# A three-block kernel on one core: the output division, the gates and the order of four engines changed

## The chip, the cores and the metric

The kernel runs on one core of one Trainium2 chip, in one launch. The time is device microseconds from the start of the program to its end; lower is better. The median of the two runs before is 338.87 us (336.84 and 340.9). One further execution was profiled.

## The reference

Three blocks follow one another, for 2 batches of 768 tokens. All data is fp32.

1. A recurrent attention with 8 heads of 40 columns. Per token, with `m` the running maximum of the log gates:

```
C = f_stab * C + i_stab * v k^T        n = f_stab * n + i_stab * k
h = C q                                denom = max(|n . q|, 1)
y = sigmoid(o_gate) * h / denom
```

2. A gated MLP with a spatial product: `h = relu(x @ w_in)` (320 to 1024 columns), split in `u` and `v`; `v` is normalised over its 512 columns (mean and variance), multiplied by a 768 x 768 spatial matrix, given a bias, multiplied with `u`, and projected to 320 columns.

3. A second MLP: `h = relu(x @ w_in2)`, a convolution of 3 taps along the sequence, `h * sigmoid(conv)`, projected to 320 columns.

## The kernel before, in words

The recurrence is computed in chunks of 128 tokens: 6 chunks a batch, 12 in all, numbered n = 0 to 11. Every fp32 product of the MLP blocks is split in high and low halves (a rounded copy made on ScalarE, the difference made on VectorE or GpSimd) and computed as three matmuls. Each engine has its own written-out list of work; they meet at semaphores only.

**The gates** (first 12 us): VectorE scans the log gates, TensorE turns the results, ScalarE takes the exponentials `gate_g` and `gate_w` (L639, L640). The row maxima `neg_m` are stored to memory, and read back for chunks 2 to 11, broadcast over the partitions, as `log_in`.

**One step n of the loop** (n = 1 to 11), in the order of each engine:

- TensorE: `scores(n)` (L446), `transpose_x(n-1)` (L482), `from_state(n)` (L454), `in_chunk(n, 0)` (L476), `hidden_v(n-1)` (L496), `in_chunk(n, 1)` (L476), `to_state(n+1)` (L465), `hidden_u` for half of a group of two chunks (L510).
- VectorE: `combine(n-1)` adds the two parts of the numerator (`numer`, L914), takes the denominator of 8 heads (`denom`, L918), forms `(1 + exp(-o)) * denom` for 320 columns (`both`, L922), inverts these 320 columns (L925) and multiplies (`x`, L928). Then `new_state(n)` (L891), `moments(n-2)` (L940 to L944), `weigh(n, 0)` (L902), `minus_mean(n-2)` (L948), `xt_low(n-1)` (L933, L935), `weigh_inter(n)` (L907), `weigh(n, 1)` (L902), `vn_low(n-2)` (L953), from n = 6 on `spatial_low` (L1029).
- ScalarE: `exp_log(n, 1)` (four exponentials, L652), `ut_relu(n-3)` (L669), from n = 5 `spatial_high` (L692), for n = 2, 3, 4 `open_gates` (`exp(-o)`, L633), `xt_high(n-1)` (L659, L660), `normalise(n-2)` (`z`, L675), `vn_high(n-2)` (L682), `exp_log(n+1, 0)`, `v_relus(n-1)` (L687).
- GpSimd: `deviation(n-2)` (`rstd`, L351), `mask_log(n+1)` (L345), `weigh_k(n+1)` (L328), `decay_state(n+1)` (L333), from n = 7 `spatial_low` (L356).
- SyncE issues all loads on one queue. k, q, v and `log_in` are loaded up to three chunks ahead into rings; a load waits until its buffer is free, and everything behind it in the queue waits too. `log_in(2)` is issued once the store of `neg_m` has landed (L271, L272).

What holds the order together: `in_chunk(n, g)` needs `weigh(n, g)`, which needs `scores(n)` and the exponentials, and for chunks 0 and 1 a mask made by GpSimd (`mask_first`, L339). `hidden_v(n-1)` needs `xt_low(n-1)`, which needs `xt_high(n-1)` and so `transpose_x(n-1)` and `combine(n-1)`. `to_state(n+1)` needs `weigh_k(n+1)`, and so the load of k.

**After the loop** come 16 `spatial` products (L524), four `project` (L537), 16 `hidden2` (L555) and 16 `project2` (L570) with the convolution between them. The change touches there only the order of the last four steps' small operations.

Of the kernel before, what the change touches and what calls it, by code (L numbers as in the profile page):

```python
# [11 lines left out]
NS = B * NC  # L12
# [40 lines left out]
def build_program(nc, qk, k, v, ig, fg, og, w_in, w_sp, b_sp, w_out, w_in2, conv, w_out2, neg_m, out):  # L53
# [59 lines left out]
    numer = a.put("numer", [128, H, DV], F32)  # L113
    both = a.put("both", [128, H, D], F32)
    x = a.put("x", [128, HD], F32)
# [4 lines left out]
    xt5 = [a.put(f"xt5{p}", [128, 2 * L], F32R) for p in range(2)]  # L120
    v_relu = a.put("v_relu", [128, FH], F32)
# [106 lines left out]
    def sync_program(sp):  # L228
# [23 lines left out]
        def load_log(n):  # L252
            if n >= EARLY + RING:
                sp.wait_ge(sem("exp_done"), 2 * (n - RING) + 2)
            sp.dma_start(log_in[n % RING][:, :, :].rearrange("p h t -> p (h t)"), neg_m[n:n + 1, :].to_broadcast([128, H * L])
                         ).then_inc(sem(f"ld_log{n % RING}"), 16)

        load_qk(0)
        load_k(0)
        load_v(0)  # L260
        for t in range(2):
            sp.dma_start(win_raw[:, t, :], w_in[t * 128:(t + 1) * 128, :]).then_inc(sem("ld_win"), 16)
        for row in (0, K5):
            sp.dma_start(win5_raw[row:row + K5, :], w_in[256:HD, :]).then_inc(sem("ld_win"), 16)
# [31 lines left out]
        for t in range(2):  # L296
            sp.dma_start(win2_raw[:, t, :], w_in2[t * 128:(t + 1) * 128, :]).then_inc(sem("ld_win2"), 16)
        for row in (0, K5):
            sp.dma_start(win25_raw[row:row + K5, :], w_in2[256:HD, :]).then_inc(sem("ld_win2"), 16)
        sp.wait_ge(sem("vn_ready"), NS)  # L300
# [9 lines left out]
    def gpsimd_program(pool):  # L310
# [42 lines left out]
        def spatial_low(c):  # L353
# [9 lines left out]
        weigh_k(1)  # L363
        decay_state(1)
        pool.wait_ge(sem("win_hi"), 3)
        pool.wait_ge(sem("dec_ready"), 1)
        pool.memset(win5_lo[LO:128, :].bitcast(F32), 0.0).then_inc(sem("pad_done"), 1)
        pool.wait_ge(sem("pad_done"), 1)
        pool.tensor_tensor(win_lo[:, 1, :], win_raw[:, 1, :], win_hi[:, 1, :].bitcast(F32), ALU.subtract
                           ).then_inc(sem("win_ready"), 1)  # L370
        for n in range(1, NS):
            if n < EARLY:
                mask_first(n, 0)
                mask_first(n, 1)
            if n > 1:
                deviation(n - 2)
            if EARLY <= n + 1 < NS:
                mask_log(n + 1)
            if gives_state(n + 1):
                weigh_k(n + 1)  # L380
                if has_state(n + 1):
                    decay_state(n + 1)
            if n > spatial_step(0):
                spatial_low(n - 1 - spatial_step(0))
        deviation(NS - 2)
# [20 lines left out]
    def tensor_program(pe):  # L406
# [174 lines left out]
        columns()  # L581
        pe.wait_ge(sem("cols_ready"), 4)
        in_chunk(0, 0)
# [45 lines left out]
    def scalar_program(act):  # L629
        def open_gates(i):  # L630
            act.wait_ge(sem(("ld_o0", "ld_o0b", "ld_o1", "ld_o1")[i]), (16, 16, 32, 32)[i])
            piece = og_b0[:, 3 * i:3 * i + 3, :] if i < 2 else og_b1[i - 2][:, :, :]
            act.activation(piece, piece, ACT.Exp, scale=-1.0).then_inc(sem("o_ready"), 1)  # L633

        act.wait_ge(sem("gate_const"), 5)
        act.activation(warm[0:R, 0:1], ones_r[:, 0:1], ACT.Exp)

# [34 lines left out]
        def normalise(n):  # L672
            act.wait_ge(sem("shift_ready"), n + 1)
            wait(act, sem("vn_ready"), n)
            act.activation(z[:, :], v_relu[:, :], ACT.Identity, bias=shift[:, 0:1], scale=rstd[:, 0:1]  # L675
                           ).then_inc(sem("z_ready"), 1)
# [7 lines left out]
        def v_relus(n):  # L684
            act.wait_ge(sem("vh_ready"), n + 1)
            wait(act, sem("z_ready"), n)
            act.activation(v_relu[:, :], p_v[:, :], ACT.Relu).then_inc(sem("v_relu_ready"), 1)  # L687

# [61 lines left out]
        exp_log(0, 0)  # L750
        for n in range(NS):
            exp_log(n, 1)
            if n == 0:
                open_gates(0)
                act.wait_ge(sem("ld_win"), 64)
                for dst, src in ((win_hi[:, 0, :], win_raw[:, 0, :]), (win_hi[:, 1, :], win_raw[:, 1, :]),
                                 (win5_hi[:, :], win5_raw[:, :])):
                    act.activation(dst, src, ACT.Copy).then_inc(sem("win_hi"), 1)
            if n > 2:
                ut_relu(group(n - 3), (n - 3) % 2)  # L760
# [12 lines left out]
            if n:  # L773
                v_relus(n - 1)
        normalise(NS - 2)
        ut_relu(group(NS - 3), 1)
        xt_high(NS - 1)
        vn_high(NS - 2)
        gt_high(0)
        gt_high(1)  # L780
# [46 lines left out]
    def vector_program(dve):  # L827
# [82 lines left out]
        def combine(n):  # L910
# [11 lines left out]
            dve.scalar_tensor_tensor(both[:, :, :], heads(o_gate(n)), 1.0, denom[:, :].unsqueeze(2).to_broadcast([128, H, D]),  # L922
                                     ALU.add, ALU.mult).then_inc(sem("both_done"), 1)
            dve.wait_ge(sem("both_done"), n + 1)
            dve.reciprocal(both[:, :, :], both[:, :, :]).then_inc(sem("both_turned"), 1)  # L925
            dve.wait_ge(sem("both_turned"), n + 1)
            wait(dve, sem("xt_raw"), n)
            dve.tensor_tensor(heads(x[:, :]), numer[:, :, 0:D], both[:, :, :], ALU.mult).then_inc(sem("x_ready"), 1)  # L928

# [103 lines left out]
        weigh(0, 1)  # L1033
        new_state(0)
        for n in range(1, NS):
# [22 lines left out]
        combine(NS - 1)  # L1058
        moments(NS - 2)
        minus_mean(NS - 2)  # L1060
        gate(0)
        xt_low(NS - 1)
        gt_low(0)
        vn_low(NS - 2)
        gate(1)
        gt_low(1)
# [105 lines left out]
```

## Time and profile before

| | |
|---|---|
| median of two runs | 338.87 us |
| the profiled execution | 338.64 us, span of the trace 336.8 us |
| TensorE matmul busy | 307.9 us, 91% |
| VectorE busy | 225.5 us, 67% |
| ScalarE busy | 155.0 us, 46% |
| GpSimd busy | 62.5 us, 19% |
| reciprocal of `both`, L925 | 25.8 us in 12 instructions |

The span of the trace is 1.8 us shorter than the time of the same execution; that difference lies outside the engines' work. The busy times are sums over stages with different limits. The first 156 us are the gates and the loop over chunks, the rest the two MLP blocks. A busy TensorE is not a TensorE at full clock: the profile gives the granted clock beside each stretch, 1.00 for 2.4 GHz and 0.50 for 1.2 GHz.

### The profile page before, as it was taken

Reading aid. Unit: us, or ns where it says so; the run is one execution under the profiler, and the core shown is the slowest. Engines: PE = TensorE matmul, PEld = TensorE weight load, DVE = VectorE, ACT = ScalarE, POOL = GpSimd, SP = SyncE. Lnnn points to the kernel's source line nnn. Section 1 sums busy time; section 2 is a strip of 40 time slices with the busy share of each in tenths; the row PEclk is TensorE's granted clock in tenths of the full one; section 3 lists DMA queues with packets and bytes.
Section 4 is the critical chain, followed back from the end, with each engine's and each line's share of the span. In section 5 each row is a group of like instructions: output and inputs, shape, how many; then the busy total and the mean of one; then the engine's idle time right before and its main releaser. Section 6 shows DMA issues by size and latency. Waiting matters only on the chain.

```text
span 336.8 us, 5223 instructions
## 1 busy us (share of the span) xinstructions
PE 307.9 (91%) x1987; PEld 289.0 (86%) x1987; DVE 225.5 (67%) x362; ACT 155.0 (46%) x312; POOL 62.5 (19%) x94
## 2 busy tenths in 40 slices
PE   7878798989898989989999998999989999999994
PEld 6766687978777878879999997999879999999994
DVE  3554957785997996895645374544646767687684
ACT  1372454474565545640413241121367565765653
POOL 2274303102314422310070000000950000000000
PEclk9955676795897895985999999999999999999999
DMA  7979665475434310000019000000000000030003
GB/s 207 234 201 343 208 187 158 133 217 157 109 86 134 93 64 2 0 0 2 0 23 299 24 2 0 0 2 0 0 2 0 3 0 0 2 117 2 0 1 119
DMA packets 12021, 26.36 MB, mean 78 GB/s; under 512 B 1500, under 2 KB 7164, under 8 KB 11996
## 3 DMA queue, kind: packets, MB, share of 16 engines
q1 hardware_dynamic: 11996, 26.02, 26.1%
q8 instruction: 16, 0.26, 0.4%
q14 instruction: 9, 0.07, 0.1%
HBM read 24.00 MB, written 2.02 MB: 77 GB/s over the span
## 4 chain that ended last, share of the span: by engine, by line
PE 61%; DVE 24%; issue 5%; DMA 3%; ACT 3%; SPq 1%; POOL 1%; ACTq 0%; DVEq 0%
PE bank L524 13%; PE bank L555 12%; PE bank L570 11%; PE bank L496 10%; PE bank L476 7%; DVE both L925 6%; PE bank L537 5%; DMA og_b<-og 3%; PE bank L510 2%; DVE decay L902 2%; DVE stats L940 2%; DVE both L922 1%; DVE numer L914 1%; DVE state L891 1%; DVE tap L995 1%
## 5 line engine op out<-in xcount | busy, mean ns | idle before, releaser
L476 PEld LDWEIGHTS bank<-v_aug,decay 128*128 128x128 f32 x192 | 34.5, 261 | 12.8 <-DVE decay L902 9.2
L476 PE MATMUL bank<-v_aug,decay 128*128 128x42 f32 x192 | 34.6, 346 | 9.2 <-DVE decay L902 7.5
L570 PE MATMUL bank<-wo_hi,hg_hi 128*128 128x320 f32 x96 | 29.8, 310 | 2.8 <-DVE hg_lo L1011 2.8
L524 PE MATMUL bank<-wsp_hi,vn_hi 128*128 128x384 f32 x96 | 32.2, 335 | 0.0
L524 PE MATMUL bank<-wsp_hi,vn_lo 128*128 128x384 f32 x96 | 32.1, 334 | 0.0
L524 PE MATMUL bank<-wsp_lo,vn_hi 128*128 128x384 f32 x96 | 32.1, 334 | 0.0
L652 ACT ACTIVATE decay<-log_in,cols 128x128 f32<-128x128 f32 x80 | 25.4, 389 | 12.0 <-PE bank L476 12.0
L570 PE MATMUL bank<-wo_lo,hg_hi 128*128 128x320 f32 x96 | 29.6, 309 | 0.0
L570 PE MATMUL bank<-wo_hi,hg_lo 128*128 128x320 f32 x96 | 29.6, 308 | 0.0
L995 DVE SCALAR_TENSOR_TENSOR tap<-h,conv_w,tap 128x768 f32<-128x768 f32 (+1 forms) x17 | 16.9, 996 | 17.8 <-ACT tap L729 17.6
L697 ACT ACTIVATE gt_hi<-gated_t 128x384 fp32r<-128x384 f32 x16 | 8.4, 525 | 40.2 <-DVE gated_t L966 40.2
L351 POOL TENSOR_TENSOR rstd<-var_eps,minus_half 128x1 f32<-128x1 f32 x12 | 6.6, 551 | 106.1 <-DVE var_eps L944 106.1
L925 DVE RECIPROCAL both<-both 128x320 f32<-128x320 f32 x12 | 25.8, 2153 | 0.4
L735 ACT ACTIVATE gate<-convd 128x768 f32<-128x768 f32 (+1 forms) x17 | 13.8, 809 | 21.7 <-DVE convd L999 21.7
L914 DVE TENSOR_TENSOR numer<-bank,mix 128x336 f32<-128x336 f32 x10 | 5.1, 508 | 25.2 <-PE bank L476 25.2
L555 PE MATMUL bank<-x_hi,win_hi 128*128 128x384 f32 x64 | 21.5, 336 | 0.4 <-ACT h L718 0.4
L555 PE MATMUL bank<-x_lo,win_hi 128*128 128x384 f32 x64 | 21.4, 335 | 0.0
L555 PE MATMUL bank<-x_hi,win_lo 128*128 128x384 f32 x64 | 21.4, 335 | 0.0
L675 ACT ACTIVATE z<-v_relu,shift,rstd 128x512 f32<-128x512 f32 x12 | 9.8, 813 | 25.0 <-DVE shift L948 25.0
L962 DVE TENSOR_TENSOR mixed<-bank,bias_sp 128x384 f32<-128x384 f32 x16 | 8.9, 556 | 17.9 <-PE bank L524 17.9
L570 PEld LDWEIGHTS bank<-wo_hi,hg_hi 128*128 128x128 f32 x96 | 18.0, 187 | 3.3 <-issue 3.3
L1006 DVE TENSOR_TENSOR hg<-h,gate 128x768 f32<-128x768 f32 (+1 forms) x17 | 15.9, 938 | 7.0 <-ACT gate L735 6.8
(156 smaller groups left out, 836.4 us busy)
## 6 DMA issues: line engine op xcount, KB each, us to landing
log_in<-neg_m SPq DMA_DIRECT2D x10, 512.0 KB, 5.2
qk<-qk SPq DMA_DIRECT2D x12, 416.0 KB
wsp_raw<-w_sp SPq DMA_DIRECT2D x6, 384.0 KB, 4.1
win_raw<-w_in SPq DMA_DIRECT2D x4, 512.0 KB, 5.5
v_aug<-v SPq DMA_DIRECT2D x12, 168.0 KB, 2.5
og_b<-og SPq DMA_DIRECT2D x4, 480.0 KB, 9.2
out<-y SPq DMA_DIRECT2D x12, 160.0 KB, 1.9
kw<-k SPq DMA_DIRECT2D x10, 160.0 KB, 4.2
```

The source lines that it names most:

```text
L476: op = pe.matmul(intra[:, h, :], decay[g][:, j * L:(j + 1) * L], v_aug[n % RING][:, h, :], start=True, stop=True)
L496: op = pe.matmul(p_v[:, :], lhs, rhs, start=(i == 0), stop=(i == len(products) - 1))
L524: op = pe.matmul(p_mix[m % 2][:, 0:NB], vs[:, b * NC + c, ds_], ws[:, c, ts], start=(i == 0), stop=(i == len(terms) - 1))
L537: op = pe.matmul(p_x[i % 2][0:w, 0:NB], ws[:, j, t * 128:t * 128 + w], g, start=(k_ == 0), stop=(k_ == len(terms) - 1))
L555: op = pe.matmul(p_h[blk][:, 0:NB], w, xx, start=(i == 0), stop=(i == len(terms) - 1))
L570: op = pe.matmul(p_y[c][:, 0:HD], g[t % 2][:, cs], w[:, t, :], start=(t == 0 and i == 0), stop=(t == KF - 1 and i == 2))
L652: op = act.activation(decay[g][:, j * L:(j + 1) * L], src, ACT.Exp, bias=cols[:, 2, r:r + 1])
L675: act.activation(z[:, :], v_relu[:, :], ACT.Identity, bias=shift[:, 0:1], scale=rstd[:, 0:1]).then_inc(sem("z_ready"), 1)
L735: act.activation(gate2[:, cs], convd[:, cs], ACT.Sigmoid).then_inc(sem("gate_ready"), 1)
L925: dve.reciprocal(both[:, :, :], both[:, :, :]).then_inc(sem("both_turned"), 1)
L995: dve.scalar_tensor_tensor(tap01[:, cs], h2[t % 2][:, moved(cs, 1)], cw[:, t, 1:2], tap0[:, cs], ALU.mult, ALU.add).then_inc(sem("tap01_do ...
L1006: dve.tensor_tensor(hg[:, cs], h2[e % 2][:, moved(cs, 1)], gate2[:, cs], ALU.mult).then_inc(sem("hg_done"), 1)
```

## The change

- **Division.** `combine` inverts the 8 denominators (`rdenom`) instead of 320 columns, multiplies the numerator by them in place (`ratio`), and then multiplies by the gate. The step that formed `both` is gone. The gates now hold `sigmoid(o)` instead of `exp(-o)`.
- **Gates.** `open_gates` uses ScalarE's Sigmoid. `open_gates(0)` stands ahead of the first exponential; the other three stay in steps 2, 3 and 4. A warm-up of Sigmoid and one of Exp stand around the first.
- **Normalisation.** `v_relu` has two buffers. `minus_mean`, `normalise`, `vn_high` and `vn_low` work on chunk n-3 instead of n-2; `moments(n-2)` moves behind `weigh(n, 1)`, and `minus_mean(n-3)` stands right behind `combine(n-1)`.
- **GpSimd.** The low half of the second tile of `w_in` moves to VectorE (`first_low(1)`); the masks of chunk 1 come ahead of the step loop; in each step the order is `decay_state(n+1)`, `weigh_k(n+1)`, `mask_log(n+1)`, `spatial_low`, `deviation(n-2)`.
- **Start.** The first three gate chunks are loaded right behind the log gates, and k of chunk 1 ahead of `w_in`; each tile of `w_in` has a semaphore of its own; ScalarE makes the high halves of `w_in` before the exponentials of chunk 1 instead of between others; TensorE runs four small matmuls where it waited for `cols_ready`.

```diff
+        sp.dma_start(og_b0[:, 0:3, :], og[:, 0:3, :]).then_inc(sem("ld_o0"), 16)
         load_qk(0)
         load_k(0)
         load_v(0)
+        load_k(1)
         for t in range(2):
-            sp.dma_start(win_raw[:, t, :], ...).then_inc(sem("ld_win"), 16)
+            sp.dma_start(win_raw[:, t, :], ...).then_inc(sem(f"ld_win{t}"), 16)
+        load_qk(1)
         for row in (0, K5):
...
-        load_qk(1)
-        sp.dma_start(og_b0[:, 0:3, :], og[:, 0:3, :]).then_inc(sem("ld_o0"), 16)
-        load_k(1)
         load_v(1)
# GpSimd
+        mask_first(1, 0)
+        mask_first(1, 1)
         pool.wait_ge(sem("win_hi"), 3)
...
-        pool.tensor_tensor(win_lo[:, 1, :], win_raw[:, 1, :], win_hi[:, 1, :].bitcast(F32), ALU.subtract)
         for n in range(1, NS):
-            if n < EARLY:
-                mask_first(n, 0)
-                mask_first(n, 1)
+            if gives_state(n + 1):
+                if has_state(n + 1):
+                    decay_state(n + 1)
+                weigh_k(n + 1)
+            if n + 1 < NS:
+                mask_log(n + 1)
+            if n > spatial_step(0):
+                spatial_low(n - 1 - spatial_step(0))
             if n > 1:
                 deviation(n - 2)
...
# ScalarE
-            act.activation(piece, piece, ACT.Exp, scale=-1.0).then_inc(sem("o_ready"), 1)
+            act.activation(piece, piece, ACT.Sigmoid).then_inc(sem("o_ready"), 1)
...
-        act.activation(warm[0:R, 0:1], ones_r[:, 0:1], ACT.Exp)
+        act.activation(warm[0:R, 0:1], ones_r[:, 0:1], ACT.Sigmoid)
+        open_gates(0)
+        act.activation(warm[0:R, 1:2], ones_r[:, 0:1], ACT.Exp)
...
-            if n:
-                xt_high(n - 1)
-            if n > 1:
-                normalise(n - 2)
-                vn_high(n - 2)
+            xt_high(n - 1)
+            if n > 2:
+                normalise(n - 3)
+                vn_high(n - 3)
+                ut_relu(group(n - 3), (n - 3) % 2)
             if n + 1 < NS:
                 exp_log(n + 1, 0)
...
# VectorE, combine
-            dve.scalar_tensor_tensor(both, o_gate, 1.0, denom (broadcast to 320 columns), ADD, MULT)
-            dve.reciprocal(both[:, :, :], both[:, :, :])
-            dve.tensor_tensor(x, numer[:, :, 0:D], both, MULT)
+            dve.reciprocal(rdenom[:, :], denom[:, :])
+            dve.tensor_tensor(ratio, ratio, rdenom (broadcast to 320 columns), MULT)
+            dve.tensor_tensor(x, ratio, o_gate, MULT)
# VectorE, loop
             combine(n - 1)
+            if n > 2:
+                minus_mean(n - 3)
             if gives_state(n):
                 new_state(n)
-            if n > 1:
-                moments(n - 2)
             if n == 1:
-                first_low(0)
+                first_low(1)
             weigh(n, 0)
-            if n > 1:
-                minus_mean(n - 2)
             xt_low(n - 1)
...
             weigh(n, 1)
             if n > 1:
-                vn_low(n - 2)
+                moments(n - 2)
+            if n > 2:
+                vn_low(n - 3)
```

## Rows read from the trace of the kernel before

**Rows 1.** Busy time by stretch, ten steps: span, busy (x count), clock, DMA, GB/s

```profile
33.60:155.96 122.36, 109.23 (x775) 97.41 (x775) 97.44 (x171) 62.12 (x150) 30.01 (x38) 0.78 0.37 107
```

**Rows 2.** Busy time by stretch, TensorE alone, single steps and a slow spell

```profile
33.60:46.90 13.30, 10.78 (x71) 0.62 0.65 194
...
118.71:132.25 13.54, 12.08 (x87) 0.73 0.07 20
...
125.20:135.00 9.80, 9.80 (x50) 0.50 0.01 2
```

**Rows 3.** Waits of TensorE up to 160 us: total, times, longest

```profile
PE bank L476 <- DVE decay L902: 7.5, 8, 2.8
PE bank L482 <- DVE x L928: 6.0, 7, 2.5
```

**Rows 4.** Timeline of step 9, VectorE and GpSimd: start, length, engine, line

```profile
118.71 0.51 DVE L914 TENSOR_TENSOR numer<-bank,mix 128x336 f32<-128x336 f32 x1 [0.28 <-PE bank L476]
...
119.98 2.15 DVE L925 RECIPROCAL both<-both 128x320 f32<-128x320 f32 x1
...
122.17 0.49 DVE L928 TENSOR_TENSOR x<-numer,both 128x320 f32<-128x320 f32 x1
...
123.28 0.69 DVE L940 BATCH_NORM_STATS2 stats<-v_relu 128x6 f32<-128x512 f32 x1
...
124.41 0.69 DVE L902 TENSOR_TENSOR decay<-bank,decay 128x512 f32<-128x512 f32 x1
...
124.97 1.10 POOL L345 TENSOR_SCALAR_AFFINE_SELECT log_in<-log_in 128x1024 f32<-128x1024 f32 x1
...
125.05 1.03 DVE L948 SCALAR_TENSOR_TENSOR shift<-mv,rstd 128x1 f32<-128x1 f32 x1
```

**Rows 5.** Timeline of TensorE in a stretch at full clock

```profile
111.74 1.16 PE L446 MATMUL bank<-qk 40*128 40x128 f32 x16
...
112.83 0.55 PE L482 MATMUL bank<-ident,x 128*128 128x128 f32 x3
...
114.12 1.09 PE L476 MATMUL bank<-v_aug,decay 128*128 128x42 f32 x8
...
115.73 0.50 PE L496 MATMUL bank<-win_hi,xt_hi 128*128 128x512 f32 x1 [0.53 <-DVE xt L935]
...
118.60 0.51 PE L465 MATMUL bank<-v_aug,kw 128*40 128x42 f32 x16
...
121.13 1.16 PE L446 MATMUL bank<-qk 40*128 40x128 f32 x16
```

**Rows 6.** Groups of instructions by line: busy, mean ns, idle before

```profile
L918 DVE SCALAR_TENSOR_TENSOR denom<-numer 128x8 f32<-128x8 f32 x12 | 2.1, 173 | 0.4
...
L633 ACT ACTIVATE og_b<-og_b 128x960 f32<-128x960 f32 x4 | 4.0, 994 | 4.9 <-DMA og_b<-og 4.9
```

**Rows 7.** Timeline of ScalarE: exponentials of a step, the table load at Sigmoid

```profile
118.77 1.28 ACT L652 ACTIVATE decay<-log_in,cols 128x128 f32<-128x128 f32 x4 [0.28 <-PE bank L476]
...
246.15 1.28 ACT L735 ACT_TABLE_LOAD   x1
247.44 0.84 ACT L735 ACTIVATE gate<-convd 128x768 f32<-128x768 f32 x1
```

**Rows 8.** Timeline of the start, ScalarE, GpSimd and TensorE

```profile
9.02 0.31 ACT L639 ACTIVATE gate_g<-gate_glog 96x128 f32<-96x128 f32 x1 [6.72 <-DVE gate_wlog L866]
...
21.96 3.42 POOL L369 TENSOR_TENSOR win_lo<-win_raw,win_hi 128x1024 fp32r<-128x1024 f32 x1
...
26.75 1.93 PE L476 MATMUL bank<-v_aug,decay 128*128 128x42 f32 x8 [2.81 <-DVE decay L902]
...
31.64 0.74 POOL L328 TENSOR_TENSOR kw<-kw,cols 128x320 f32<-128x320 f32 x1 [4.03 <-DMA kw<-k]
```

**Rows 9.** DMA issues of the first 8 us: count, KB each, us to landing

```profile
v_aug<-v SPq DMA_DIRECT2D x1, 168.0 KB, 10.9
...
kw<-k SPq DMA_DIRECT2D x1, 160.0 KB, 4.0
```

More of the change, by code:

```diff
@@ L113, in build_program @@
     numer = a.put("numer", [128, H, DV], F32)
-    both = a.put("both", [128, H, D], F32)
+    ratio = numer[:, :, 0:D]
     x = a.put("x", [128, HD], F32)
@@ L120, in build_program @@
     xt5 = [a.put(f"xt5{p}", [128, 2 * L], F32R) for p in range(2)]
-    v_relu = a.put("v_relu", [128, FH], F32)
+    v_relu = [a.put(f"v_relu{p}", [128, FH], F32) for p in range(2)]
     z = a.put("z", [128, FH], F32)
@@ L126, in build_program @@
     denom = a.put("denom", [128, H], F32)
+    rdenom = a.put("rdenom", [128, H], F32)
     stats = a.put("stats", [128, 6], F32)
@@ L260, in sync_program @@
         load_v(0)
+        load_k(1)
         for t in range(2):
-            sp.dma_start(win_raw[:, t, :], w_in[t * 128:(t + 1) * 128, :]).then_inc(sem("ld_win"), 16)
+            sp.dma_start(win_raw[:, t, :], w_in[t * 128:(t + 1) * 128, :]).then_inc(sem(f"ld_win{t}"), 16)
+        load_qk(1)
         for row in (0, K5):
-            sp.dma_start(win5_raw[row:row + K5, :], w_in[256:HD, :]).then_inc(sem("ld_win"), 16)
-        load_qk(1)
-        sp.dma_start(og_b0[:, 0:3, :], og[:, 0:3, :]).then_inc(sem("ld_o0"), 16)
-        load_k(1)
+            sp.dma_start(win5_raw[row:row + K5, :], w_in[256:HD, :]).then_inc(sem("ld_win2"), 16)
         load_v(1)
@@ L296, in sync_program @@
         for t in range(2):
-            sp.dma_start(win2_raw[:, t, :], w_in2[t * 128:(t + 1) * 128, :]).then_inc(sem("ld_win2"), 16)
+            sp.dma_start(win2_raw[:, t, :], w_in2[t * 128:(t + 1) * 128, :]).then_inc(sem("ld_second"), 16)
         for row in (0, K5):
-            sp.dma_start(win25_raw[row:row + K5, :], w_in2[256:HD, :]).then_inc(sem("ld_win2"), 16)
+            sp.dma_start(win25_raw[row:row + K5, :], w_in2[256:HD, :]).then_inc(sem("ld_second"), 16)
         sp.wait_ge(sem("vn_ready"), NS)
@@ L364, in gpsimd_program @@
         decay_state(1)
+        mask_first(1, 0)
+        mask_first(1, 1)
         pool.wait_ge(sem("win_hi"), 3)
[L366 to L370, printed above, removed]
-        for n in range(1, NS):
-            if n < EARLY:
-                mask_first(n, 0)
-                mask_first(n, 1)
+        pool.wait_ge(sem("masked"), 4)
+        pool.memset(win5_lo[LO:128, :].bitcast(F32), 0.0).then_inc(sem("win_ready"), 1)
+        pool.wait_ge(sem("win_ready"), 1)
+        for n in range(1, NS):
+            if gives_state(n + 1):
[6 more added lines that the diff above has]
+                spatial_low(n - 1 - spatial_step(0))
             if n > 1:
                 deviation(n - 2)
[L377 to L384, printed above, removed]
         deviation(NS - 2)
@@ L581, in tensor_program @@
         columns()
-        pe.wait_ge(sem("cols_ready"), 4)
+        keep_warm(4)
         in_chunk(0, 0)
@@ L674, in normalise @@
             wait(act, sem("vn_ready"), n)
-            act.activation(z[:, :], v_relu[:, :], ACT.Identity, bias=shift[:, 0:1], scale=rstd[:, 0:1]
+            act.activation(z[:, :], v_relu[n % 2][:, :], ACT.Identity, bias=shift[:, 0:1], scale=rstd[:, 0:1]
                            ).then_inc(sem("z_ready"), 1)
@@ L685, in v_relus @@
             act.wait_ge(sem("vh_ready"), n + 1)
-            wait(act, sem("z_ready"), n)
-            act.activation(v_relu[:, :], p_v[:, :], ACT.Relu).then_inc(sem("v_relu_ready"), 1)
+            wait(act, sem("z_ready"), n - 1)
+            act.activation(v_relu[n % 2][:, :], p_v[:, :], ACT.Relu).then_inc(sem("v_relu_ready"), 1)
         def spatial_high(c, blk):
@@ L750, in scalar_program @@
         exp_log(0, 0)
-        for n in range(NS):
-            exp_log(n, 1)
[L753 to L760, printed above, removed]
+        exp_log(0, 1)
+        for t, (dst, src) in enumerate(((win_hi[:, 0, :], win_raw[:, 0, :]), (win_hi[:, 1, :], win_raw[:, 1, :]),
+                                        (win5_hi[:, :], win5_raw[:, :]))):
+            act.wait_ge(sem(f"ld_win{t}"), 16 if t < 2 else 32)
+            act.activation(dst, src, ACT.Copy).then_inc(sem("win_hi"), 1)
+        exp_log(1, 0)
+        for n in range(1, NS):
+            exp_log(n, 1)
             if spatial_step(0) <= n < spatial_step(NC):
@@ L919, in combine @@
             dve.wait_ge(sem("denom_done"), n + 1)
+            dve.reciprocal(rdenom[:, :], denom[:, :]).then_inc(sem("denom_turned"), 1)
+            dve.wait_ge(sem("denom_turned"), n + 1)
+            dve.tensor_tensor(ratio, ratio, rdenom[:, :].unsqueeze(2).to_broadcast([128, H, D]), ALU.mult
+                              ).then_inc(sem("ratio_done"), 1)
+            dve.wait_ge(sem("ratio_done"), n + 1)
             if n % 3 == 0:
                 dve.wait_ge(sem("o_ready"), n // 3 + 1)
[L922 to L926, printed above, removed]
             wait(dve, sem("xt_raw"), n)
-            dve.tensor_tensor(heads(x[:, :]), numer[:, :, 0:D], both[:, :, :], ALU.mult).then_inc(sem("x_ready"), 1)
+            dve.tensor_tensor(heads(x[:, :]), ratio, heads(o_gate(n)), ALU.mult).then_inc(sem("x_ready"), 1)
         def xt_low(n):
@@ L1058, in vector_program @@
         combine(NS - 1)
+        minus_mean(NS - 3)
         moments(NS - 2)
-        minus_mean(NS - 2)
         gate(0)
         xt_low(NS - 1)
+        vn_low(NS - 3)
+        minus_mean(NS - 2)
         gt_low(0)
+        gate(1)
         vn_low(NS - 2)
-        gate(1)
         gt_low(1)
```

21 lines of the change are left out of this document (12 added, 9 removed).

## The prediction

> **What bounds the kernel now.** I read the busy time by stretch first, then the waits of TensorE, then the timeline of single steps. From the end of step 1 to the end of step 11, ten steps take 122.36 us, 12.2 each [rows 1]. TensorE is busy 109.23 us of them, so only 13.1 us are idle; but its mean clock is 0.78. The reader is to see both halves of the loss: waiting, and work done at 1.2 instead of 2.4 GHz. The spell from 125.20 to 135.00 runs at 0.50 although TensorE never rests in it [rows 2]: it came on behind waits for `x` and for `weigh`, and stayed. I counted six such spells of 7 to 10 us in the ten steps. A step with a long one takes 13.54 us [rows 2], the average 12.2.
>
> The waits are VectorE's: `in_chunk` waits 7.5 us in all for `weigh`, the transposes 6.0 for `x` [rows 3]. One step shows why [rows 4]. From `numer` at 118.71 VectorE needs 3.95 us to the end of `x` (122.17 + 0.49), 2.15 of them the reciprocal of 320 columns. `new_state` follows, then `moments` takes 1.13 us (123.28 to 124.41), and only then comes `weigh(n, 0)`. Behind it `minus_mean`, one column wide, takes 1.03 us and ends with GpSimd's mask (124.97 + 1.10).
>
> What can TensorE do at full clock without waits? [Rows 5]: scores 1.09 us (to 112.83), transposes and `from_state` 1.29 (to 114.12), `in_chunk(n, 0)` 1.0, `hidden_v` and `in_chunk(n, 1)` 2.87 (115.73 to 118.60), `to_state` and `hidden_u` 2.53 (to 121.13). Sum 8.8 us. That is the floor of a step.
>
> **The change, part by part.**
>
> *Division.* Gone: the 320-column reciprocal (2.15 us [rows 4]) and the step before it; new: 8 columns, and one multiplication of the kind of `x`, 0.49. No row has a reciprocal of 8 columns. It lies between 0.17 us (another operation on 128x8 [rows 6]) and 2.15 (if the length hung on nothing but the operation). I take 0.25 with its handover, since the width is that of the first row. `combine`: 0.75 to the end of the denominator, 0.25, 0.52, 0.49, together 2.0 instead of 3.95: 1.95 less, in every step.
>
> *Moments and mean.* 1.13 us of `moments` leave the path ahead of `weigh(n, 0)`; `minus_mean` enters it at about 0.15, its operands long ready, and its 1.03 behind `weigh` goes.
>
> *A step after.* With `numer` at 0: `x` done at 2.0, `minus_mean` 2.15, `new_state` 2.8. TensorE ends `to_state`, `hidden_u` (2.53) and scores (1.09) at about 3.5, so `weigh(n, 0)` ends at 4.2. Transposes and `from_state` end at 4.8: `in_chunk(n, 0)` no longer waits. The transposes end near 4.0, `xt_high` and `xt_low` take 1.3, 5.3; TensorE asks for it at 5.8. `weigh(n, 1)` ends at 6.5, asked for at 7.7. `moments`, `vn_low` and `spatial_low` fill 6.5 to 8.7, when `numer` is due: covered, but with nothing to spare. Late next would be `numer`, with 1.5 us of slack to `x`. VectorE's busy time falls from 9.7 us a step [rows 1] to about 6.9. TensorE becomes the bound at 8.8; for small misfits I take 9.1.
>
> *Ports.* `minus_mean` ended with the mask of GpSimd [rows 4], and the two new multiplications come while GpSimd has only `deviation` left, since `decay_state(n+1)` waits for `new_state(n)`, behind them. So I add nothing. By the Trainium skill (GPSIMD Engine Reference, Specifications), VectorE instructions with two inputs in SBUF contend with GpSimd; `ratio` and `x` are of that kind, and if GpSimd's work met one of them in each step as it met `shift`, with 0.9 us lost, the sum would be 8 us higher; that `shift` ended with the mask agrees with the rule.
>
> *Gates.* `open_gates` 1 to 3 now stand between exponentials, so a table load goes ahead of each and of the exponentials behind it: six loads of 1.28 us, the next activation 0.01 us after the load [rows 7]. A step of ScalarE, 6.2 us on average [rows 1], becomes about 9.2 in steps 2, 3 and 4 with the gate's 0.99 [rows 6]: over the 8.8 by 0.4, 1 us in all. The bound from the other side is nothing, where TensorE is slower there anyway. The Trainium skill (ScalarE: Activation LUTs, What ACT_TABLE_LOAD costs) has some 1.38 us of drain beside the 1.28 us, 2.66 for each switch; by that the three steps would take about 9 us more and not 1. The trace shows no such drain at the one switch it has.
>
> *First loads.* og (480 KB) goes ahead of qk, k and v. k landed at 2.19 + 4.0 = 6.2 us [rows 9]; at the 250 KB/us of these loads everything moves by 1.9, so qk lands by 8.0 at the latest, where its scores began at 7.7: 0 to 0.3 us, I take 0. The gate lands at about 6.3; sigmoid 1.0 and table load 1.28 end at 8.6, `gate_g` runs at 9.02 [rows 8]: hidden by 0.4. v of chunk 1 stays last, at 17.9 (issue at 7.01, 10.9 us to landing [rows 9]), and holds `to_state(1)` and all behind it on TensorE, and the store of `neg_m` in the same queue. So nothing is won before 18.3. Loads of the later ring keep their times.
>
> *Steps 1 and 2.* GpSimd loses 3.42 us of `win_lo` (VectorE does it in 1.2, in waiting time), and its masks come first. `in_chunk(1, 0)` waited 2.81 us until 26.75 [rows 8]; it now starts at about 23.4, and step 1 ends near 30.2 instead of 33.6. But k of chunk 2 lands at 31.64 [rows 8], so `to_state(2)` cannot run before 32.4, against 33.5: 1.1 won. Now `mask_log(2)` is queued behind `weigh_k(2)` and ends at 33.5 instead of 27.6; the exponentials of chunk 2 follow at 33.5 and 35.4 (1.28 each [rows 7]), after them the load and the gate, so `xt_high(1)` runs at 39.0 and `hidden_v(1)` at about 40.4 instead of 41.8. Step 2 ends near 45.3, before 46.9 [rows 2]: 1.6 won.
>
> *Clock.* Without the waits the falls should be rarer, not gone: step 2 is still slow and waits. I take two spells in place of six. A spell like that of [rows 2] does half the work of its 9.8 us: 4.9 at most, 4 for a shorter one; two cost 8. Bounds: none, and as many as now.
>
> **Sum**, against the profiled execution: 338.64 us, a span of 336.8 and 1.8 around it; it lies 0.2 below the median of the runs. Steps 3 to 11 take 109.1 us now (122.36 - 13.30 [rows 1, 2]); after: 9 x 9.1 = 82, table loads 1, clock 8, 91. That is 18 less. Step 2: 1.6. The last `hidden_u` behind the loop ran in a slow spell: 1.5. Everything behind is TensorE at full clock and stays. 338.6 - 21 = **317 us**. With no spell and 8.8 a step it is 306, with four spells 325.
>
> **Rivals.**
>
> 1. *The clock keeps falling.* TensorE's narrow matmuls (42 columns behind weight loads of 128) would pull it down without waits too. For: the spell of [rows 2] lasts through unbroken work. Against: it began behind waits each time. If 45% of the time stays slow as now, 83 us of steps become 104: 5 + 1.6 + 1.5 less, about 331 (326 to 336). Chance 0.17.
> 2. *Table switches dearer.* ScalarE drains at each switch, twice the 1.28 of the row: steps 2 to 4 then hang on ScalarE at about 11.7 us, 8 us more: 325. Chance 0.07.
> 3. *The reciprocal is not shortened* (2.15 us at any width), so that the division doesn't do what it says. VectorE's chain is then 10.6 us a step instead of 8.7, 9 x 1.6 = 14 more: 331. Chance 0.03.
> 4. *Slower: GpSimd's new order.* `mask_log(n+1)` is now behind `decay_state` and `weigh_k(n+1)`, which waits for a load; it waited 4.03 us once [rows 8]. The chain k, mask, exponentials, `weigh` has about 4 us of slack in a step. If k came later than that in every step, the excess would count in full: from 2.4 us of excess the gain is gone, at 3.2 the time is 346. Against: DMA moves 107 GB/s in these steps, at a share of 0.37 [rows 1]. Chance 0.04.
>
> **Numbers.** The forecast (306 to 325) has 0.64, the rivals 0.31, and 0.05 is for what I don't see. A measurement of this kernel can tell 2%, 6.8 us, from no change: faster is below 332.1, slower above 345.6. Faster: 0.64, and 0.07, and two thirds of rivals 1 and 3: 0.84; slower 0.05; within 2% 0.11. The range reaches over the forecast and half of rival 1: 305 to 331.
>
> **What would show it.** Right: `rdenom` under 0.3 us; steps of 9 us with TensorE over 95% busy and clock near 1; wait of L902 and of `x` near zero; ScalarE with 9 table loads of 1.28. Wrong: slow spells in every other step; ScalarE idle behind its loads; TensorE waiting for `xt` or for `numer`, which would make VectorE the bound; GpSimd's mask late behind k beyond step 2. An end of step 2 later than 46.9 would refute the start.

## The result, and the profile after

The changed kernel takes 304.32 us (median of 11 runs, 302.11 to 305.86) against 337.51 us for the kernel before (10 runs): a ratio of 0.903, 95% interval 0.899 to 0.907. The forecast of 317 us had the direction, and its range of 305 to 331 us ends 0.7 us above the measured median: the gain is half as large again as the one forecast (33.2 us between the medians, 21.9 forecast). Medians are taken over all runs; the ratios and their intervals leave out the slow runs, those more than 1.5% above the fastest of their kernel. The profiled execution took 302.53 us, 36.1 less than the one before.

The page of the changed kernel, busy times (share, instructions), and the busy tenths of TensorE and its granted clock in 40 slices:

```profile
PE 282.9 (94%) x1995; PEld 268.8 (90%) x1995; DVE 195.2 (65%) x363; ACT 162.3 (54%) x320; POOL 64.2 (21%) x93
...
PE   7897789999999999999999799999799999999994
...
PEclk9697759999999999999999999999999999999999
```

TensorE does the same matmuls but for 8 instructions more, and is busy 25 us less, while its idle time falls by 11.6 us: work that ran at a low clock now runs at full clock. Where it lies is seen by stretch (span, then busy time of TensorE, its weight loads, VectorE, ScalarE, GpSimd, then clock, DMA share and GB/s). The changed kernel, step 2 and then steps 3 to 11:

```profile
31.23:44.97 13.74, 10.90 (x71) 9.73 (x73) 7.16 (x15) 8.80 (x19) 5.08 (x6) 0.63 0.83 230
44.97:120.95 75.98, 75.59 (x709) 69.24 (x710) 62.27 (x154) 59.20 (x140) 30.53 (x34) 1.00 0.47 138
```

The kernel before, steps 3 to 11:

```profile
46.90:155.96 109.06, 98.45 (x708) 87.84 (x709) 88.03 (x154) 56.20 (x136) 26.99 (x34) 0.80 0.33 96
```

Nine steps fall from 109.06 to 75.98 us, 33.1 us less. TensorE rests 0.4 us in them instead of 10.6, and its clock is 1.00 throughout. Step 2 ends 1.9 us earlier, and what follows step 11 is 1.6 us shorter (179.2 instead of 180.8 us), since `hidden_u` behind the loop no longer runs in a slow spell. 33.1 + 1.9 + 1.6 = 36.6 us, the whole difference of the spans. The waits of TensorE in those nine steps, which answer to [rows 3], are down to one line:

```profile
PE bank L474 <- DVE decay L902: 0.4, 1, 0.4
```

The timeline of step 10 of the changed kernel (start, length, engine, line) answers to [rows 4]:

```profile
104.34 1.09 POOL L346 TENSOR_SCALAR_AFFINE_SELECT log_in<-log_in 128x1024 f32<-128x1024 f32 x1
104.38 0.51 DVE L914 TENSOR_TENSOR numer<-bank,mix 128x336 f32<-128x336 f32 x1
...
104.92 0.53 DVE L918 SCALAR_TENSOR_TENSOR denom<-numer 128x8 f32<-128x8 f32 x1
105.40 1.02 POOL L357 TENSOR_TENSOR wsp_lo<-wsp_raw,wsp_hi 128x384 fp32r<-128x384 f32 x1
105.49 0.20 DVE L920 RECIPROCAL rdenom<-denom 128x8 f32<-128x8 f32 x1
...
105.73 1.04 DVE L922 TENSOR_TENSOR numer<-numer,rdenom 128x320 f32<-128x320 f32 x1
106.80 0.49 DVE L928 TENSOR_TENSOR x<-numer,og_b 128x320 f32<-128x320 f32 x1
106.81 1.16 PE L444 MATMUL bank<-qk 40*128 40x128 f32 x16
107.21 0.15 DVE L948 SCALAR_TENSOR_TENSOR shift<-mv,rstd 128x1 f32<-128x1 f32 x1
...
107.91 0.55 PE L480 MATMUL bank<-ident,x 128*128 128x128 f32 x3
...
108.09 0.69 DVE L902 TENSOR_TENSOR decay<-bank,decay 128x512 f32<-128x512 f32 x1
...
112.94 0.51 DVE L914 TENSOR_TENSOR numer<-bank,mix 128x336 f32<-128x336 f32 x1
```

The step is 8.56 us (104.38 to 112.94). The reciprocal takes 0.20 us, `shift` 0.15 instead of 1.03. `x` ends at 107.29 and the transposes ask for it at 107.91: the division is covered, with 0.6 us to spare. The reader should also see what the prediction did not expect: GpSimd's mask and `wsp_lo` lie over `denom` and `ratio`, which take 0.53 and 1.04 us instead of 0.17 and 0.49. This is so only beside the borders of the batches. Chunk 11 gives no state, so step 10 has no `decay_state` that would hold GpSimd back. In step 9, as in steps 3 and 6 to 8, there is one:

```profile
95.81 0.51 DVE L914 TENSOR_TENSOR numer<-bank,mix 128x336 f32<-128x336 f32 x1
...
96.36 0.17 DVE L918 SCALAR_TENSOR_TENSOR denom<-numer 128x8 f32<-128x8 f32 x1
...
96.80 0.50 DVE L922 TENSOR_TENSOR numer<-numer,rdenom 128x320 f32<-128x320 f32 x1
...
97.33 0.49 DVE L928 TENSOR_TENSOR x<-numer,og_b 128x320 f32<-128x320 f32 x1
...
98.56 0.75 POOL L334 TENSOR_TENSOR state_dec<-state,dec 104x336 f32<-104x336 f32 x1 [2.75 <-DVE state L891]
...
99.95 1.09 POOL L346 TENSOR_SCALAR_AFFINE_SELECT log_in<-log_in 128x1024 f32<-128x1024 f32 x1
```

There `x` ends 2.01 us after the start of `numer`, and the mask comes behind it.

The start is the place where the change at first costs time. TensorE and ScalarE at the start of the changed kernel:

```profile
8.86 1.58 PE L444 MATMUL bank<-qk 40*128 40x128 f32 x16 [1.53 <-DMA qk<-qk]
...
10.36 3.78 PE L427 MATMUL bank<-gate_negM,ident 96*128 96x128 f32 x16
...
12.47 1.14 ACT L653 ACTIVATE decay<-bank,cols 128x128 f32<-128x128 f32 x4 [3.07 <-PE bank L427]
...
16.33 1.09 PE L474 MATMUL bank<-v_aug,decay 128*128 128x42 f32 x8
...
20.66 0.51 PE L463 MATMUL bank<-v_aug,kw 128*40 128x42 f32 x16
...
32.14 0.73 POOL L329 TENSOR_TENSOR kw<-kw,cols 128x320 f32<-128x320 f32 x1 [7.49 <-DMA kw<-k]
```

The first scores wait 1.53 us for qk, which now stands behind the gates in the queue; the clock falls at 9.5 us, 0.6 us behind that wait, the 16 matmuls of L427 take 3.78 us, and the first exponentials come 2.5 us later than before. `to_state(1)` runs at 20.66; in the kernel before it ran at 18.32. By the start of step 2 the changed kernel is ahead again, at 31.23 against 33.60 us.

### The profile page after: what moved, and what is told of

Its sections match the earlier page's. It is cut to its first block, busy times and chain, and to the rows that moved or that the text cites. A ratio compares the mean times of both kernels' runs of the same rounds, so it can differ in the third digit from the quotient of the medians.

```text
span 300.2 us, 5245 instructions
## 1 busy us (share of the span) xinstructions
PE 282.9 (94%) x1995; PEld 268.8 (90%) x1995; DVE 195.2 (65%) x363; ACT 162.3 (54%) x320; POOL 64.2 (21%) x93
## 4 chain that ended last, share of the span: by engine, by line
PE 78%; DVE 8%; ACT 5%; issue 4%; DMA 2%; POOL 1%; SPq 0%; POOLq 0%; DVEq 0%; ACTq 0%
PE bank L523 15%; PE bank L554 13%; PE bank L569 12%; PE bank L509 8%; PE bank L495 8%; PE bank L474 6%; PE bank L536 6%; PE bank L444 4%; PE bank L452 2%; DMA qk<-qk 2%; PE bank L427 2%; PE bank L480 1%; ACT decay L653 1%; DVE tap L995 1%; PE bank L463 1%
## 5 line engine op out<-in xcount | busy, mean ns | idle before, releaser
L474 PEld LDWEIGHTS bank<-v_aug,decay 128*128 128x128 f32 x192 | 25.0, 197 | 2.9 <-DVE decay L902 2.0
L474 PE MATMUL bank<-v_aug,decay 128*128 128x42 f32 x192 | 25.1, 282 | 1.5 <-DVE decay L902 1.5
L736 ACT ACTIVATE gate<-convd 128x768 f32<-128x768 f32 (+1 forms) x17 | 13.8, 809 | 22.0 <-DVE convd L999 21.9
L902 DVE TENSOR_TENSOR decay<-bank,decay 128x512 f32<-128x512 f32 x24 | 16.5, 686 | 8.5 <-PE bank L444 7.1
L352 POOL TENSOR_TENSOR rstd<-var_eps,minus_half 128x1 f32<-128x1 f32 x12 | 10.0, 833 | 49.0 <-DVE var_eps L944 49.0
L719 ACT ACTIVATE h<-bank 128x384 f32<-128x384 f32 x32 | 15.3, 483 | 7.4 <-PE bank L554 7.4
L523 PEld LDWEIGHTS bank<-wsp_hi,vn_hi 128*128 128x128 f32 x96 | 18.0, 188 | 0.1
```

Of the source, the lines that this page charges most:

```text
L474: op = pe.matmul(intra[:, h, :], decay[g][:, j * L:(j + 1) * L], v_aug[n % RING][:, h, :], start=True, stop=True)
L523: op = pe.matmul(p_mix[m % 2][:, 0:NB], vs[:, b * NC + c, ds_], ws[:, c, ts], start=(i == 0), stop=(i == len(terms) - 1))
L719: act.activation(h2[t % 2][:, 1 + blk * NB:1 + (blk + 1) * NB], p_h[blk][:, 0:NB], ACT.Relu).then_inc(sem("relu_done"), 1)
L902: dve.tensor_tensor(decay[g][:, :], p_s[g][:, :, :].rearrange("p h t -> p (h t)"), decay[g][:, :], ALU.mult).then_inc(sem("weights_ready"), 1)
```

## The experiments

Times are medians. Each ratio is to the kernel before, run on the same chip beside it. The edits are given in short; `...` stands for code left out.

**The division alone on the kernel before** (`b_div`).

```diff
-  both = (o_gate + 1) * denom; reciprocal(both, 320 columns); x = numer * both
+  rdenom = reciprocal(denom, 8 columns); ratio = numer * rdenom; x = ratio * o_gate
-  act.activation(piece, piece, ACT.Exp, scale=-1.0)
+  act.activation(piece, piece, ACT.Sigmoid)
```

> The kernel before with the division alone changed: 8 denominators inverted, the gates as sigmoids in their old places, nothing else. Theory A (VectorE's chain was the cause, and the waits it made brought the slow clock with them): combine takes 2.0 us instead of 3.95, weigh(n, 0) ends at 4.6 of a step, xt_low about 0.6 us late behind minus_mean, so 9.4 us a step and one or two slow spells left: 315 to 321 us. Rival B (the reciprocal was hidden behind hidden_u and scores, and moving the moments did it): 330 us or more.

Measured: 307.12 us, ratio 0.904 (0.897 to 0.912). Steps 3 to 11 of its trace, the waits of TensorE in them, and VectorE and GpSimd in step 9:

```profile
42.63:124.02 81.39, 77.07 (x709) 69.69 (x710) 70.58 (x155) 60.91 (x140) 27.04 (x34) 1.00 0.44 129
```

```profile
PE bank L497 <- DVE xt L936: 3.8, 8, 0.9
PE bank L477 <- DVE decay L903: 0.4, 1, 0.4
```

```profile
100.16 0.69 DVE L941 BATCH_NORM_STATS2 stats<-v_relu 128x6 f32<-128x512 f32 x1
...
101.29 0.69 DVE L903 TENSOR_TENSOR decay<-bank,decay 128x512 f32<-128x512 f32 x1
101.86 1.10 POOL L346 TENSOR_SCALAR_AFFINE_SELECT log_in<-log_in 128x1024 f32<-128x1024 f32 x1
101.93 1.04 DVE L949 SCALAR_TENSOR_TENSOR shift<-mv,rstd 128x1 f32<-128x1 f32 x1
102.89 0.41 DVE L934 TENSOR_TENSOR xt_lo<-bank,xt_hi 128x256 fp32r<-128x256 f32 x1
```

Rival B falls: the reciprocal was not hidden. Nearly all of the gain comes with the division: 0.904 and the changed kernel's 0.903 are not told apart. Its steps are longer than those of the changed kernel (81.39 against 75.98 us for nine), but its step 2 ends 2.3 us earlier, at 42.63. The wait for `xt` behind `minus_mean` is where theory A put it, and with it a step takes 9.04 us on average. But theory A's slow spells did not come: with a wait in eight of nine steps, of 0.2 to 0.9 us, the clock stays at 1.00, and the time is 8 us below theory A's range.

**The normalisation alone on the kernel before** (`b_norm`), with GpSimd's `deviation` last.

```diff
             combine(n - 1)
+            minus_mean(n - 3)
             new_state(n)
-            moments(n - 2)
             weigh(n, 0)
-            minus_mean(n - 2)
...
             weigh(n, 1)
-            vn_low(n - 2)
+            moments(n - 2)
+            vn_low(n - 3)
```

> The kernel before with the normalisation alone moved one step later (two v_relu buffers, moments behind weigh(n, 1), minus_mean behind combine, deviation last on GpSimd), the division of 320 columns kept. Theory A: weigh(n, 0) ends at 5.5 of a step where TensorE asks at 4.8, 9.5 us a step, some slow spells left: 316 to 323 us. Rival B (moments are what matters): 310 or less. Rival C (only the shorter division matters): 332 or more.

Measured: 326.05 us, ratio 0.963 (0.956 to 0.969). Steps 3 to 11, and waits:

```profile
46.78:144.95 98.17, 92.04 (x709) 82.65 (x710) 79.33 (x154) 55.90 (x136) 28.84 (x32) 0.83 0.36 107
```

```profile
PE bank L482 <- DVE x L930: 5.3, 6, 1.4
PE bank L476 <- DVE decay L904: 0.8, 1, 0.8
```

Something over a third of the gain, and 3 us slower than theory A expected: I had left out that `x` itself, at 3.95 us, is late for the transposes. The slow spells stay, the clock is 0.83. Rivals B and C both fall.

**The old division put back into the changed kernel** (`a_olddiv`).

```diff
-  rdenom = reciprocal(denom); ratio = numer * rdenom; x = ratio * o_gate
+  both = (o_gate + 1) * denom; reciprocal(both); x = numer * both
-  act.activation(piece, piece, ACT.Sigmoid)
+  act.activation(piece, piece, ACT.Exp, scale=-1.0)
```

> The changed kernel with the old division put back (both, its reciprocal of 320 columns, exp gates), all else as changed. Theory A: 1.95 us more in VectorE's chain, of which 0.7 to 0.9 reach TensorE in each of nine steps: 310 to 316 us, more if slow spells come back. Rival B (division covered): 304 to 306 us.

Measured: 320.02 us (314.56 to 325.50), ratio 0.935 (0.923 to 0.947). Its runs spread over 11 us, and the profiled one is among the longer. The slow spells are back in it: 0.91 over steps 3 to 11, with waits for `x` of up to 1.9 us.

```profile
46.85:139.53 92.68, 84.75 (x709) 76.05 (x710) 79.56 (x155) 54.68 (x136) 30.64 (x34) 0.91 0.38 113
```

```profile
PE bank L480 <- DVE x L928: 7.1, 9, 1.9
```

Rival B falls. What the old division costs in the whole is 11 us by the ratios (0.935 against 0.903, with 7 to 15 inside this run's interval) and 16 us by the medians. The ratios do not tell it from the 6 to 12 us that theory A gave to lateness alone; that spells come back and add to it is seen in the trace, where nine steps take 92.68 us, 16.7 more than in the changed kernel.

**Filler matmuls in the kernel before** (`b_fill`), where TensorE waited. Nothing is removed; only work is added.

```diff
             scores(n)
+            filler(2)
             transpose_x(n - 1)
             from_state(n)
+            filler(4)
             in_chunk(n, 0)
+            if n > 1:
+                wait(pe, sem("v_relu_ready"), n - 1)
+                filler(2)
             hidden_v(n - 1)
```

> The kernel before with filler matmuls (128x128 identity, results overwritten) put where TensorE waited: 2 before the transposes, 4 before in_chunk(n, 0), 2 before hidden_v. Only the clock can gain. Theory A (the waits bring the slow spells): the clock of the ten steps rises from 0.78 to over 0.95, a step takes 11.0 us as VectorE sets it, 325 to 330 us. Rival D (the narrow matmuls pull the clock down, waits or not): spells as before and the fillers added, 338 to 342 us.

Measured: 324.87 us, ratio 0.956 (0.946 to 0.966). Steps 3 to 11 by stretch, and the fillers in them by line:

```profile
44.08:142.11 98.03, 95.74 (x853) 86.61 (x854) 88.08 (x154) 56.24 (x136) 27.02 (x34) 1.00 0.36 107
```

```profile
L413 PE MATMUL bank<-ident 128*128 128x128 f32 x144 | 22.4, 288 | 0.0
```

This is the cleanest run of the study. VectorE's list is untouched (88.08 us busy against 88.03), TensorE does 144 instructions more, and nine steps are 11.0 us shorter, because the clock is 1.00. Most of its steps take 11.03 us, VectorE's chain. The other executions bear it out: the mean clock of the whole kernel is 0.956 to 1.000 in the four with fillers and 0.888 to 0.929 in the seven without. So the waits brought the slow spells, and rival D falls. By these traces, of the 33.1 us that the change takes from these steps, 11.0 can be had by the clock alone; the other 22.1 come with the shorter chain.

**Moments put back ahead of `weigh`** (`a_mom`).

```diff
             new_state(n)
+            moments(n - 2)
             weigh(n, 0)
...
             weigh(n, 1)
-            moments(n - 2)
```

> The changed kernel with moments(n-2) put back ahead of weigh(n, 0), all else as changed. Theory A (the step is TensorE's 8.55 us, and after the short division VectorE has slack ahead of weigh): moments' 1.13 us fit in the wait for scores; weigh ends at 4.6 where TensorE asks at 4.8: 303 to 306 us. Rival E (each us on VectorE's list counts): steps of 9.1 us or more as with the division alone, 308 us or more.

Measured: 303.43 us, ratio 0.903 (0.898 to 0.909), as the changed kernel. Steps 3 to 11:

```profile
45.63:122.58 76.95, 75.71 (x709) 69.22 (x710) 63.57 (x155) 59.30 (x140) 27.84 (x34) 1.00 0.47 136
```

1.13 us on VectorE ahead of `weigh` cost 1.0 us in nine steps, 0.1 a step. With the short division, moving `moments` is worth next to nothing. Rival E falls: what the steps of `b_div` lack is not `moments`. That it is `minus_mean` behind `weigh`, held by GpSimd's mask (101.86 and 101.93 in the lines of `b_div`), is read from the wait for `xt` behind it; no run moves `minus_mean` alone.

**Late first gate loads** (`a_oglate`).

```diff
-        sp.dma_start(og_b0[:, 0:3, :], ...)   # ahead of load_qk(0)
         ...
         load_qk(1)
+        sp.dma_start(og_b0[:, 0:3, :], ...)
...
-        open_gates(0)                          # ahead of the first exponentials
+        open_gates(0)                          # between the second and third tile of w_in
```

> The changed kernel with the first gate chunks loaded behind qk of chunk 1 again and opened by ScalarE between the second and third tile of w_in; the sigmoid stays. Theory F (og ahead of qk delays the first scores, the exponentials and the clock of the start): the first in_chunk runs near 12.7 us instead of 16.3; step 2 ends 1 to 2 us earlier than 44.97, held by k of chunk 2: 302 to 304 us. Rival G (the start is hidden by the loads anyway): 304 to 306 us.

Measured: 302.35 us, ratio 0.900 (0.894 to 0.906). The start of its trace:

```profile
7.25 1.16 PE L444 MATMUL bank<-qk 40*128 40x128 f32 x16
8.34 2.05 PE L427 MATMUL bank<-gate_negM,ident 96*128 96x128 f32 x16
12.27 1.09 PE L474 MATMUL bank<-v_aug,decay 128*128 128x42 f32 x8 [0.60 <-DVE decay L902]
```

The first `in_chunk` is 4.1 us earlier, as theory F has it, and step 2 ends at 43.97 against 44.97. The time differs from that of the changed kernel by less than the intervals tell apart: the mechanism is shown, its worth in the whole is not.

**Gates without table loads** (`a_tanh`): tanh lies in the table of Exp, and its trace shows none of the six loads.

```diff
-  act.activation(piece, piece, ACT.Sigmoid)
+  act.activation(piece, piece, ACT.Tanh, scale=0.5)
-  ratio = ratio * rdenom; x = ratio * o_gate
+  ratio = (ratio * 0.5) * rdenom; x = (o_gate + 1) * ratio
```

> The changed kernel with sigmoid(o) formed as (1 + tanh(o / 2)) / 2, Tanh being in the same table as Exp: no table loads between exponentials, the same number of VectorE instructions. My term for the loads was 1 us. Theory A: step 2 loses its wait of 1.1 us for xt_high and little else, 302 to 304 us. Rival H (the loads cost more, by drains): 300 or less.

Measured: 302.34 us, ratio 0.899 (0.892 to 0.906). Against the changed kernel, too, this is inside the intervals. Rival H's 300 us or less lies just below the interval (0.892 of 337.5 us is 301). The medians put the six table loads at 1 to 2 us; the intervals leave room for nothing up to some 4 us.

**Three changes at the start together** (`a_best1`): tanh, late gates, and on GpSimd

```diff
+            if n == 1:
+                mask_log(2)
             ... decay_state(n + 1); weigh_k(n + 1)
-            mask_log(n + 1)
+            if 1 < n < NS - 1:
+                mask_log(n + 1)
```

> The changed kernel with three things: tanh for the gates, the first gate chunks loaded late, and mask_log(2) ahead of weigh_k(2) on GpSimd in step 1 only. Theory A: all three act on the first 45 us, step 2 ends near 41 instead of 45, steps 3 to 11 stay at 8.5: 299 to 301 us. Rival G (k of chunk 2 holds the start whatever is done): 303 to 305 us.

Measured: 300.48 us (299.88 to 303.46), ratio 0.896 (0.889 to 0.903). The median lies in theory A's range, but the interval reaches into rival G's. Its profiled run, the longest of the four, ends step 2 at 44.85 and not at 41, so theory A's step 2 is not shown: a slow spell lies over all of it.

```profile
25.00:48.00 23.00, 20.79 (x113) 18.45 (x113) 10.85 (x26) 8.64 (x22) 4.21 (x7) 0.50 0.86 269
```

**The changed kernel again, k of chunk 2 early, and fillers at the start** (`a_same`, `a_best2`, `a_best3`). The last two are built on `a_best1`, with its three changes.

```diff
         load_log(2)
+        load_k(state_chunk(2))        # a_best2 and a_best3
         load_qk(2)
...
             from_state(n)
+            if n < 3: filler(4)       # a_best3 only
             in_chunk(n, 0)
+            if n == 1: pe.wait_ge(sem("exp_done"), 2 * EARLY); filler(3)      # a_best3 only
             hidden_v(n - 1)
```

> The changed kernel as it is, for comparison on the same chip: 303 to 305 us, ratio to the kernel before 0.90.

> The run with tanh gates, late first gate chunks and mask_log(2) first, and k of chunk 2 loaded right behind the first log_in instead of behind three log_in and three gate loads. Theory I (what is left at the start is the load of k behind the gates' loads): to_state(2) follows in_chunk(1, 1) at once, 1.1 us won, 298.5 to 300 us. Rival J (the start is set by where the slow spell falls, not by k): 300 to 301 us, as without it.

> The same, and filler matmuls in steps 1 and 2 where TensorE waited: 4 before in_chunk(n, 0), 3 before hidden_v(0). Theory J (the slow spell of the start, 24 us in the trace of the run with three changes, comes on behind these waits): it shrinks or goes, 296 to 298 us. Rival I (only the load of k counts): the fillers add up to 1 us in step 2, 299 to 301 us.

Measured: 303.29 us, ratio 0.904 (0.897 to 0.911), for the changed kernel; 296.69 us (292.69 to 297.27) with k early, where no interval was given, the quotient of the medians being 0.881; 294.48 us (292.75 to 300.76), ratio 0.874 (0.867 to 0.881), with the fillers. The slow spell of the start and the whole of step 2 in the profiled run of `a_best2`, then the slow spell in that of `a_best3`:

```profile
24.50:38.00 13.50, 13.50 (x72) 12.00 (x71) 5.89 (x15) 4.29 (x12) 3.11 (x5) 0.50 1.03 323
28.00:39.13 11.13, 11.13 (x71) 9.99 (x73) 5.89 (x15) 3.33 (x10) 3.06 (x4) 0.55 1.01 295
```

```profile
15.50:24.90 9.40, 9.40 (x65) 8.83 (x64) 7.39 (x14) 3.96 (x12) 5.89 (x6) 0.50 0.72 215
```

The medians of `a_best2` and `a_best3` lie below every range that was expected of them. By the quotients (0.881 against 0.896 for `a_best1`) k early is worth about 5 us, more than the 1.1 us of its wait. In the trace of `a_best2` TensorE does not rest in step 2 (busy 11.13 of 11.13 us), though it still waits three times in step 1, and the spell is 13.5 us instead of the 23 in that of `a_best1`. So `to_state(2)` follows at once, as theory I has it; that the shorter spell comes from the missing wait is argued from one trace of each. Whether the fillers add to it is not settled, since the runs overlap. The version with all five changes is 3% faster than the changed kernel on the same chip, with intervals that don't touch (0.867 to 0.881 against 0.897 to 0.911).

## Why the prediction was right and where it was wrong

**The bound and the mechanism: right.** VectorE's chain made the waits and the waits made the slow spells. `b_div`, `b_norm` and `b_fill` each show one link of it. What failed is the size of what follows when the waits go: the term for the clock first, and the length of a step.

**Division: right.** 0.25 us was taken for the 8-column reciprocal; it takes 0.20. `combine` was put at 2.0 us and takes 2.01 in step 9. `b_div` gives 0.904 of the time with that step alone.

**Moments and mean: the parts mis-sized against each other.** Of the 0.6 us a step between `b_div` (9.04 us) and the changed kernel (8.44), `moments` off the path is worth 0.1 (`a_mom`, 8.55). The other 0.5 go to `minus_mean` off the path behind `weigh`, less what the table loads make: in `b_div` steps 3 and 4, which have them, take 9.66 us, where steps 7 to 10 take 9.1. The working had the reason: with `x` at 2.0 us, `weigh` waits for scores until 3.5 anyway.

**The step after: mis-sized.** I summed the floor to 8.8 us from [rows 5] and took 9.1 for misfits. Full steps take 8.56 or 8.57, and TensorE never shows the misfits. The average over steps 3 to 11 is 8.44, since steps 5, 6 and 11, at the borders of the batches, lack `from_state` or `to_state` and take 8.00, 8.43 and 8.01. 82 us were forecast for nine steps, 76.0 measured: 6 us.

**Clock: the step that failed.** Two slow spells, 8 us, were put into steps 3 to 11. There is none, and the term measured 0; the last spell of the loop ends at 43.5 us, before step 2 does. The working had let the waits go and kept a third of their spells without a place for them. `b_div` shows how far that was off: even waits of 0.2 to 0.9 us in eight of nine steps bring none. Rival 1, that the narrow matmuls pull the clock down by themselves, is refuted by 76 us at 1.00. (Its price was also too low by its own terms: 83 us of which 45% of the time stays at half clock make 83 / 0.775 = 107 us, not 104.)

**Table loads: 1 us forecast, 0.1 seen in steps 3 to 11.** The 9.2 us that the working gives to ScalarE's step is not the sum of the figures it names (6.2, twice 1.28 and 0.99 make 9.8). ScalarE is busy 7.96 us in step 3 and 8.62 in step 4; TensorE waits for it in neither, and step 4 takes 8.71 us where it takes 8.57 in `a_tanh`. In step 2 they make `xt_high` late. ScalarE there:

```profile
35.86 1.27 ACT L653 ACTIVATE decay<-log_in,cols 128x128 f32<-128x128 f32 x4
37.15 1.28 ACT L632 ACT_TABLE_LOAD   x1
38.44 1.00 ACT L632 ACTIVATE og_b<-og_b 128x960 f32<-128x960 f32 x1
39.35 0.37 ACT L660 ACTIVATE xt_hi<-bank 128x256 fp32r<-128x256 f32 x1
```

The exponentials end at 37.13, the load starts at 37.15 and the gate at 38.44: 1.28 us and nothing beside it, so rival 2 falls. The Trainium skill (ScalarE: Activation LUTs, What ACT_TABLE_LOAD costs) adds about 1.38 us of drain to each switch; the trace has no room for it, and the measurement decides.

**Ports: right in five steps of nine, and right in the sum.** I let the new multiplications run beside `deviation` only, as `decay_state` holds GpSimd until `new_state`. That holds in steps 3 and 6 to 9, where `ratio` takes 0.49 to 0.50 us. In steps 4, 5, 10 and 11 no `decay_state` stands ahead, and GpSimd's mask or `wsp_lo` lies over `denom` or `ratio`; in step 10 they lose 0.9 us together. The slack to the transposes pays it. The Trainium skill (GPSIMD Engine Reference, Specifications) says that VectorE instructions with two inputs in SBUF contend with GpSimd, and the trace agrees: 1.04 us for `ratio` beside `wsp_lo` in step 10, 0.50 alone in step 9.

**First loads: wrong.** I took 0, with 0.3 us as the most. qk came 1.5 us late, and the clock fell behind that wait; the 16 matmuls that followed took 3.78 us instead of 2.05. Step 1 ended at 31.23 us instead of the 30.2 forecast. Two errors met: the rate of the loads just then, and a wait priced without the clock. The end of step 2 was met all the same (44.97 against 45.3 forecast), as k of chunk 2 held it. That it came so close is in part luck: in `a_same`, the same kernel, it is 46.41.

**The sum.** Steps 3 to 11 were forecast at 91 us (82, 1 and 8) and took 76.0: 15 us, the whole error of 317.5 (before it was rounded) against 302.5. 8 of them are the clock, 6 the step, 1 the table loads. The start's 0.3 us and a larger difference between time and span (2.3 us instead of 1.8) about cancel. The lower bound of 306 had no spells but kept 8.8 us a step; nine times the 0.36 us by which that is too long are 3.2 us, and that is why even it was too high.

**GpSimd's order (rival 4):** `mask_log(2)` did come late behind k (ScalarE waited for it until 34.20), in step 2 alone.

## What to carry to other kernels

Where TensorE shows a clock under 1 beside waits, a wait can cost twice, as time and as clock: price the waits with the slow spells that they bring, and let both go together when the waits go. Filler matmuls in the waits are a cheap test of it, and they give the clock's share apart from the chain's. When a chain is cut in two places, ask which cut still counts after the other; here moving `moments`, behind the short division, was worth a tenth of a microsecond a step.

## What the runs showed of the hardware that was not expected

- Waits of up to 0.9 us in eight of nine steps left the clock at 1.00 for 81 us (`b_div`); with waits of up to 1.9 us it fell again (`a_olddiv`, 0.91). In the kernel before no wait in steps 3 to 11 was over 1.0 us either, but there were 17 of them, 10.5 us in all, and the clock was 0.80. What decides is not settled: steps with a long wait often have other waits near it.
- 144 instructions more on TensorE made nine steps 11.0 us shorter.
- Reciprocal on VectorE: 2.15 us for 320 columns, 0.20 for 8, so some 6.2 ns a column (1.95 us over 312 columns), where a multiplication of 320 columns takes 0.49 us in all.
- A VectorE instruction of one column (`shift`) took 1.04 us when GpSimd's mask ran, and 0.15 when it did not.
- Within one kernel the mean clock does not order the times. The longest of the four executions of `b_div` (310.24 us) had the highest clock of the four, 0.988; so had those of `b_norm` (327.59 us, 0.935) and of `b_fill` (328.12 us, 1.000). No trace was kept of these three, so what made them longer is open.
